# Attention and two dense blocks: other lists of all engines at the hand-over, and six weight pieces on VectorE

### Which function is being tuned?

```python
def _attn_ref(q, k, v, tau):                       # (4, 8, 576, 64)
    scores = scale * np.matmul(q, k.transpose(0, 1, 3, 2))
    thresh = np.max(scores, axis=-1, keepdims=True) - tau
    scores = np.where(scores >= thresh, scores, -1000000000.0)
    attn = np.exp(scores - np.max(scores, axis=-1, keepdims=True))
    attn = attn / (np.sum(attn, axis=-1, keepdims=True) + 1e-09)
    return np.matmul(attn, v)
def _moe_ref(x, w_in, w_out):                      # 2304 tokens, 512 -> 2048 -> 512
    h = x @ w_in
    sp = np.where(h > 20.0, h, np.log1p(np.exp(np.minimum(h, 20.0))))
    return (h * np.tanh(sp)) @ w_out
def _moe2_ref(x, w_a, w_b, w_out):                 # 512 -> 1536 -> 512
    return ((x @ w_a) * (x @ w_b)) @ w_out
# the attention output, as (2304, 512), goes through _moe_ref and then _moe2_ref
```

### Which lines change?

Between the last pair and the first dense steps the lists of TensorE, ScalarE, VectorE and GpSimd are put in another order. GpSimd makes two low weight pieces instead of three, and makes them ahead of the early normalisation of the last pair. VectorE makes the third ahead of the last `inverse`. The first two steps of ScalarE's first dense block (`ff1_block`) are moved in among the last transposes' evacuations and weight pieces. In the last chunk of the first dense block, six low weight pieces of the second block go from GpSimd to VectorE.

```diff
--- before.py
+++ after.py
@@ -141,7 +141,7 @@
         stage_of = [q % (4 if q < FEW else 2) for q in range(NW1 + NW2)]
         ORDER1 = [0, 2, 4, 6] + [n for f in range(4, NF1) for n in (2 * (f - 4) + 1, 2 * f)] + [2 * f + 1 for f in range(NF1 - 4, NF1)]
         PLACE1 = [ORDER1.index(n) for n in range(NW1)]
-        BY_POOL, AHEAD1, AHEAD2 = 3, 20, 6
+        BY_POOL, AHEAD1, AHEAD2 = 2, 20, 6
 
         def x_chunk(c):
 
@@ -438,20 +438,23 @@
             p = PAIRS - 1
             transpose(p - 1, 9)
             transpose(p - 1, 10)
-            for j in range(PIECES):
+            for j in range(3):
                 values(p - 1, j)
-                if j < 4:
-                    transpose(p, j)
+            transpose(p, 0)
+            transpose(p, 1)
+            for j in range(3, PIECES):
+                values(p - 1, j)
+            transpose(p, 2)
+            transpose(p, 3)
             h_step(0, 0, True)
-            transpose(p, 4)
-            transpose(p, 5)
-            transpose(p, 6)
+            for i in range(4, 7):
+                transpose(p, i)
             h_step(0, 1, True)
             transpose(p, 7)
             transpose(p, 8)
             values(p, 0)
+            values(p, 1)
             transpose(p, 9)
-            values(p, 1)
             transpose(p, 10)
             h_step(0, 2, True)
             for j in range(2, PIECES):
@@ -628,54 +631,38 @@
                 two_pairs(m)
             two_pairs(PAIRS - 2)
             p = PAIRS - 1
-            evacuate(p - 1, 9)
-            evacuate(p - 1, 10)
-            weight_hi(4)
-            weight_hi(5)
-            weight_hi(6)
-            for i in range(4):
-                evacuate(p, i)
-                weight_hi(7 + i)
-            x_out(p - 1)
-            exp_h(0, 0, True)
-            for i in range(4, 7):
-                evacuate(p, i)
-                weight_hi(7 + i)
-            for i in range(7, GROUPS):
-                evacuate(p, i)
             def g_hi_of(F, f, first):
                 act.wait_ge(s_g, F + 2)
                 if f > 3 or not first:
                     act.wait_ge(s_y, F - 3)
                 act.activation(g_hi1[f % 4][:], m_g[:], ACT.Copy).then_inc(s_gh, 1)
 
-            def ff1_chunk(c, first, last):
-
-                for f in range(NF1):
-                    F = NF1 * c + f
-                    act.wait_ge(s_n, F + 1)
-                    if f or not first:
-                        act.wait_ge(s_e, 2 * F)
-                    act.activation(m_r[:], m_n[f % 2][:], ACT.Ln, bias=2.0).then_inc(s_ln, 1)
-                    if f:
-                        g_hi_of(F - 1, f - 1, first)
-                    act.wait_ge(s_ln, F + 1)
-                    act.activation(m_r[:], m_r[:], ACT.Exp, scale=-1.0).then_inc(s_r, 1)
-                    if f == 0 and not first:
-                        y_out(c - 1)
-                    if f < NF1 - 1:
-                        exp_h(F + 1, f + 1)
-                    else:
-                        g_hi_of(F, f, first)
-                        if not last:
-                            exp_h(F + 1, 0)
-                    if f == 0 and first:
-                        for q in range(14, AHEAD1):
-                            weight_hi(q)
-                        x_out(PAIRS - 1)
-                    if first:
-                        if f and AHEAD1 + f - 1 < NW1:
-                            weight_hi(AHEAD1 + f - 1)
+            def ff1_block(c, f, first, last):
+
+                F = NF1 * c + f
+                act.wait_ge(s_n, F + 1)
+                if f or not first:
+                    act.wait_ge(s_e, 2 * F)
+                act.activation(m_r[:], m_n[f % 2][:], ACT.Ln, bias=2.0).then_inc(s_ln, 1)
+                if f:
+                    g_hi_of(F - 1, f - 1, first)
+                act.wait_ge(s_ln, F + 1)
+                act.activation(m_r[:], m_r[:], ACT.Exp, scale=-1.0).then_inc(s_r, 1)
+                if f == 0 and not first:
+                    y_out(c - 1)
+                if f < NF1 - 1:
+                    exp_h(F + 1, f + 1)
+                else:
+                    g_hi_of(F, f, first)
+                    if not last:
+                        exp_h(F + 1, 0)
+
+            def ff1_chunk(c, first, last, begin=0):
+
+                for f in range(begin, NF1):
+                    ff1_block(c, f, first, last)
+                    if first and AHEAD1 + f - begin < NW1:
+                        weight_hi(AHEAD1 + f - begin)
                     if last and f >= NF1 - 2 * AHEAD2 and f % 2 == 0:
                         weight_hi(NW1 + (f - NF1) // 2 + AHEAD2)
                     if f == NF1 - 2:
@@ -687,7 +674,41 @@
                 for d in range(KD):
                     act.activation(x_chunk(c)[:, d, :], YB[d][:, 0:CH], ACT.Copy).then_inc(s_yev, 1)
 
-            ff1_chunk(0, True, False)
+            evacuate(p - 1, 9)
+            evacuate(p - 1, 10)
+            weight_hi(4)
+            weight_hi(5)
+            evacuate(p, 0)
+            evacuate(p, 1)
+            weight_hi(6)
+            weight_hi(7)
+            x_out(p - 1)
+            evacuate(p, 2)
+            evacuate(p, 3)
+            weight_hi(8)
+            weight_hi(9)
+            exp_h(0, 0, True)
+            evacuate(p, 4)
+            evacuate(p, 5)
+            evacuate(p, 6)
+            weight_hi(10)
+            ff1_block(0, 0, True, False)
+            weight_hi(11)
+            weight_hi(12)
+            evacuate(p, 7)
+            evacuate(p, 8)
+            weight_hi(13)
+            weight_hi(14)
+            evacuate(p, 9)
+            evacuate(p, 10)
+            weight_hi(15)
+            weight_hi(16)
+            ff1_block(0, 1, True, False)
+            weight_hi(17)
+            weight_hi(18)
+            x_out(p)
+            weight_hi(19)
+            ff1_chunk(0, True, False, 2)
             with act.Fori(1, NCH - 1) as c:
                 ff1_chunk(c, False, False)
             ff1_chunk(NCH - 1, False, True)
@@ -847,8 +868,6 @@
             dve.wait_ge(s_tau, 16)
             for m in range(0, PAIRS, 2):
                 two_pairs(m)
-            inverse(PAIRS - 1, 1)
-
             def sub(o, a, b):
                 return dve.tensor_tensor(o, a, b, ALU.subtract)
 
@@ -895,12 +914,14 @@
                     dve.tensor_tensor(m_g[:], m_hn[:], m_e[:], ALU.mult).then_inc(s_g, 1)
                     if f < NF1 - 1:
                         hn_of(F + 1, f + 1)
-                    if first and f == 0:
-                        for q in range(14, AHEAD1):
+                    if first and f < 2:
+                        for q in range(11, 17) if f == 0 else range(17, AHEAD1):
                             weight_lo(q)
                     g_lo_of(F, f)
-                    if first and f and AHEAD1 + f - 1 < NW1:
-                        weight_lo(AHEAD1 + f - 1)
+                    if first and f > 1 and AHEAD1 + f - 2 < NW1:
+                        weight_lo(AHEAD1 + f - 2)
+                    if last and f >= NF1 - 2 * AHEAD2 and f % 2 == 0:
+                        weight_lo(NW1 + (f - NF1) // 2 + AHEAD2)
                     if f == NF1 - 2:
                         x_lo_of(0 if last else c + 1, c + 1)
                 if not last:
@@ -911,17 +932,19 @@
 
             def weight_lo(q):
                 dve.wait_ge(s_whi, q + 1)
-                sub(w_slot(ORDER1[q], 1), stage[stage_of[q]][:], w_slot(ORDER1[q], 0).bitcast(f32)).then_inc(s_wlo, 1)
-
+                at = ORDER1[q] if q < NW1 else q
+                sub(w_slot(at, 1), stage[stage_of[q]][:], w_slot(at, 0).bitcast(f32)).then_inc(s_wlo, 1)
+
+            dve.wait_ge(s_wlo, BY_POOL)
+            weight_lo(2)
+            inverse(PAIRS - 1, 1)
             x_lo_of(0, 0)
-            dve.wait_ge(s_wlo, BY_POOL)
-            for q in range(BY_POOL, 11):
+            for q in range(3, 10):
                 weight_lo(q)
             guard_u(0)
             n_of(0, 0)
             hn_of(0, 0)
-            for q in range(11, 14):
-                weight_lo(q)
+            weight_lo(10)
             ff1_chunk(0, True, False)
             with dve.Fori(1, NCH - 1) as c:
                 ff1_chunk(c, False, False)
@@ -1005,15 +1028,16 @@
                 normalise(m, 1)
                 sums(m + 1, 0)
                 split_lo(m + 2, 0)
+                if m == PAIRS - 2:
+                    for q in range(BY_POOL):
+                        weight_lo(q)
                 normalise(m + 1, 0)
                 split_lo(m + 2, 1)
-            for q in range(BY_POOL):
-                weight_lo(q)
             sums(PAIRS - 1, 1)
             normalise(PAIRS - 1, 1)
 
-            pool.wait_ge(s_wlo, NW1)
-            for q in range(NW1, NW1 + NW2):
+            pool.wait_ge(s_wlo, NW1 + AHEAD2)
+            for q in range(NW1 + AHEAD2, NW1 + NW2):
                 weight_lo(q)
 
 # ---- launch: numpy only lays the inputs out
```

### What did one profiled run look like?

The page is one execution under the profiler, slowest core; times in us unless marked ns, Lnnn a source line. Parts: engine busy times, 40 slices in busy tenths (PEclk is TensorE's granted clock), DMA queues, the critical chain, the costliest instruction groups (busy, mean ns, idle before and its releaser), DMA issues.

```text
span 1158.4 us, 18484 instructions
## 1 busy us (share of the span) xinstructions
PE 1126.7 (97%) x6648; PEld 1018.7 (88%) x6648; DVE 695.7 (60%) x1469; ACT 556.3 (48%) x1083; POOL 294.8 (25%) x347
## 2 busy tenths in 40 slices
PE   5999999998899999999999999999999999999998
PEld 4677777775799999999999999999999999999997
DVE  6999999996698888788787984321121221211211
ACT  4889888897555445454544554332121121211211
POOL 4899999997000000000000115620000000000000
PEclk9999999999999999999999999999999999999999
DMA  6333444333321000000000003310000000000000
GB/s 145 94 82 77 106 101 98 79 87 112 100 65 28 1 1 0 0 0 0 0 0 0 19 29 91 117 39 28 1 27 0 0 27 0 27 0 0 28 1 28
DMA packets 32044, 47.45 MB, mean 41 GB/s; under 512 B 5872, under 2 KB 15088, under 8 KB 31984
## 3 DMA queue, kind: packets, MB, share of 16 engines
q1 hardware_dynamic: 31504, 46.09, 15.1%
q10 hardware_dynamic: 480, 0.59, 0.2%
HBM read 41.94 MB, written 4.72 MB: 40 GB/s over the span
## 4 chain that ended last, share of the span: by engine, by line
PE 92%; DVE 4%; ACT 1%; DMA 1%; issue 1%; POOL 1%; ACTq 0%; DVEq 0%; POOLq 0%
PE XO L281 6%; PE YB L344 6%; PE YB L346 6%; PE YB L345 6%; PE HB L346 6%; PE HB L344 6%; PE HB L345 6%; PE PT L263 5%; PE AB L344 4%; PE OB L412 4%; PE BB L346 4%; PE OB L411 4%; PE AB L346 4%; PE AB L345 4%; PE BB L344 4%; PE BB L345 4%
## 5 line engine op out<-in xcount | busy, mean ns | idle before, releaser
L936 DVE TENSOR_TENSOR bc<-AB,bc 128x384 f32<-128x384 f32 x72 | 40.1, 557 | 260.7 <-ACT bc L703 260.7
L965 POOL TENSOR_TENSOR W<-stage,W 128x512 fp32r<-128x512 f32 x39 | 52.7, 1373 | 432.3 <-ACT W L492 432.2
L703 ACT ACTIVATE bc<-BB 128x384 f32<-128x384 f32 x72 | 35.3, 490 | 262.4 <-PE BB L346 259.4
L344 PE MATMUL YB<-g_hi,W 128*128 128x384 f32 x384 | 129.9, 338 | 4.9 <-DVE g_lo L853 4.9
L346 PE MATMUL YB<-g_hi,W 128*128 128x384 f32 x384 | 129.6, 337 | 0.0
L345 PE MATMUL YB<-g_lo,W 128*128 128x384 f32 x384 | 129.6, 337 | 0.0
L344 PE MATMUL HB<-x_hi,W 128*128 128x384 f32 x384 | 129.4, 337 | 0.0
L345 PE MATMUL HB<-x_lo,W 128*128 128x384 f32 x384 | 129.2, 336 | 0.0
L346 PE MATMUL HB<-x_hi,W 128*128 128x384 f32 x384 | 129.1, 336 | 0.0
L504 ACT ACTIVATE e_sb<-S,nmax 128x576 f32<-128x576 f32 x139 | 102.9, 742 | 20.5 <-DVE nmax L737 20.1
L737 DVE TENSOR_REDUCE nmax<-S 128x1 f32<-128x576 f32 x139 | 104.7, 753 | 10.1 <-PE S L240 5.4
(11 more groups left out here) (92 smaller groups left out, 2600.4 us busy)
## 6 DMA issues: line engine op xcount, KB each, us to landing
stage<-w SPq DMA_DIRECT2D x68, 256.0 KB, 2.7
qk_raw<-qkT SPq DMA_DIRECT2D x32, 288.0 KB, 4.0
v_sb<-v SPq DMA_DIRECT2D x16, 320.0 KB, 3.5
out<-xT SPq DMA_DIRECT2D x18, 256.0 KB, 2.6
qk_raw<-qkT SPq DMA_DIRECT2D x30, 144.0 KB, 3.4
qk_raw<-qkT SPq DMA_DIRECT2D x30, 128.0 KB, 3.9
qk_raw<-qkT SPq DMA_DIRECT2D x30, 16.0 KB, 3.6
qk_raw<-qkT ACTq DMA_DIRECT2D x2, 144.0 KB, 5.8
```

The costliest lines, as they stand in the source:

```text
L344: pe.matmul(o, w_hi, m_hi, start=first, stop=False)
L965: pool.tensor_tensor(w_slot(at, 1), stage[stage_of[q]][:], w_slot(at, 0).bitcast(f32), ALU.subtract).then_inc(s_wlo, 1)
```

### What were the times without the change?

| what | value |
|---|---|
| time, median of 3 runs | 1161.17 us (1160.11 to 1162.51) |
| the profiled execution: its time, its span | 1160.23 us, 1158.4 us |
| TensorE, VectorE, ScalarE, GpSimd busy | 97%, 60%, 48%, 25% |
| TensorE clock granted, 280 to 285 us | 0.66 of full speed |
| TensorE clock granted, 300 to 310 us | 0.87 of full speed |
| TensorE busy, 275 to 280 us | 1.90 of 5 us |
| TensorE busy, 300 to 310 us | 5.54 of 10 us |
| TensorE idle for `g_lo`, 600 to 800 us | 0.5 us, once |

### What did the forecast say?

TensorE was taken as the bound; 8 us from the hand-over and 0.5 from the last chunk gave 1161.2 - 8.5 = 1152.7 us, 8 times in 10 between 1149.5 and 1158.0 us.

### Did it help?

New time over old: 0.9897, so faster.

| | before | after |
|---|---|---|
| time, median of four executions | 1160.64 us | 1148.93 us |
| ratio after to before, 95% interval | | 0.9897 (0.9884 to 0.9911) |
| profiled execution: time, span | 1160.23, 1158.4 us | 1148.08, 1146.3 us |
| TensorE idle, 262 to 312 us (50 us less its busy time) | 8.87 us | 2.28 us |
| first up-projection starts | 284.99 us | 278.63 us |

The change saves 11.7 us of the median, 1.0%. The forecast was 1152.7 us with a range down to 1149.5: the direction was right, and the gain is larger than the range allowed. One of the four executions of the changed kernel took 1383.51 us at a mean clock of 0.75, and it is left out of the ratio.

What follows compares the result with a forecast made beforehand.

Steps and rivals of the forecast that it cites:

- What bounds the kernel: TensorE, busy for 97% of the span; only idle and slow-clock time at the attention-to-dense hand-over, about 11.5 us, is winnable.
- The first wait and its cause: TensorE idle 3.10 us ahead of a transpose, from GpSimd's three low pieces; late normalisations to start about 4 us sooner.
- The second wait: TensorE idle 4.46 us ahead of the first down-projection, which was to start near 300 instead of 307.9 us.
- The sum: Hand-over from attention to dense blocks: of about 11.5 us idle and slow-clock time, 8 us expected back.
- new small waits: Same hand-over stretch: 3.5 us of the 11.5 left as not won.
- The small gaps before: TensorE's smaller gaps from 270 to 312 us, put at some 1.0 us in all.
- The forecast's own walk: New lists followed by durations: first dense product near 280 instead of 285 us, first down-projection near 300 instead of 307.9.
- the slow opening of the down-projection: Behind the second gap, matmuls of twice their usual length, costing about 1.5 us in all.
- The last chunk: VectorE no longer competes with GpSimd there; TensorE's wait of 0.5 us goes, so 0.5 us more gain.
- The way to a slower kernel: Six low pieces on VectorE, evacuations behind weight pieces; lagging transfers keep the down-projection waiting, third slow-clock stretch: 1164 us; slower 0.06.

### Why the gain was 11.7 us and not 8.5

The main cause is that TensorE lost two long waits and the slow clock behind each. Between 262 and 312 us its idle time fell from 8.87 to 2.28 us, which is 6.6 us. Behind the first wait, eight transposes and sixteen value matmuls had taken 4.99 us at the low clock, where the same matmuls took 3.41 us just ahead of it: 1.6 us. The down-projection behind the second wait took 1.4 us less (3.47 against 2.08 us for its 12 matmuls). That is 9.6 of the 11.7 us.

- **What bounds the kernel: right.** The forecast said that TensorE is the bound and that only its idle and slow time around the hand-over can be won, about 11.5 us. Nearly all of the change lies there.
- **The first wait and its cause: right, but not the only way to close it.** This wait of 3.10 us ahead of a transpose near 277 us was said to come from three low weight pieces on GpSimd, which held back the stage buffers, the transfers and ScalarE's list; the late normalisations behind them were said to start 4 us sooner. They started at 272.96 instead of 276.81 us. With those pieces alone put early in the kernel before, the wait fell from 3.10 to 0.91 us and the time by 4.0 us. With them alone put back in the changed kernel, the time rose by 4.2 us, but mainly by another wait: 0.62 us ahead of the transposes, 2.25 us for the late normalisation, and the slow clock behind. So the other new lists too take most of the wait of 3.10 us away. The forecast named one of them, the evacuations standing behind two pieces instead of three. Put back alone, that order cost 0.3 us, which these times cannot tell from nothing; how much is its work and how much that of TensorE's new list isn't shown.
- **The second wait: its end too late, its cause left out.** This one is of 4.46 us, ahead of the first down-projection. The forecast followed the lists to a first down-projection at about 300 us; it came at 297.59. And it told of no reason why that wait should go, beyond the earlier transfers, which aren't it: with GpSimd's pieces alone early the wait was still 3.83 us. The reason is the place of ScalarE's first dense block. Before, it stood behind the last evacuation, VectorE's low pieces stood behind that block, the next transfer (3.42 us) behind those pieces, and the copy of the values and the block's first result `g` behind that transfer. With the block alone put back behind the last evacuations the wait was 4.96 us, the clock fell again and the time was 5.1 us longer, the most of any part. With the block early and GpSimd's pieces late there was no such wait. The early block alone, in the kernel before, wasn't tried.
- **The sum: the step that failed.** Of 11.5 us of idle and slow-clock time the forecast took back only 8 and left 3.5 for new small waits, a size without a reason. Only 2.28 us of waits stayed, 0.96 of it (0.32 and 0.64) had stood there before, and the one new wait is of 1.32 us; so the term was 1.2 us too large. The small gaps before came to 1.31 us (0.33, 0.64 and 0.34), not to 1.0. With both clock losses gone this stretch gave 9.6 us and not 8. The forecast's own walk did not bear out the 8 either: 307.9 less 300 is 7.9 us, and the slow opening of the down-projection, which it put at some 1.5 us, comes behind that point and has to be added, which makes 9.4.
- **A gain not counted: fewer turns on TensorE.** The changed list puts values and transposes in groups. With the alternating list put back the kernel took 1149.60 us, 0.7 more. The forecast had no term for it.
- **The last chunk: right in kind, too small to be timed.** The forecast gave 0.5 us to six low weight pieces that go from GpSimd to VectorE in the last chunk of the first dense block. TensorE's wait of 0.5 us is gone from the trace. With the six pieces put back on GpSimd the wait was back, but the kernel took 1148.60 us, no more than the changed one.
- **The way to a slower kernel did not occur.** The forecast feared six low weight pieces on VectorE ahead of the first low part of `g`. They do stand there, as six did in the kernel before, and VectorE waited 2.08 us for one of them; yet that low part was done by 295.0 us, 2.6 us before it was needed.

The three parts that show in the times, put back one at a time, cost 4.2, 5.1 and 0.7 us, together 10.0 of 11.7; since parts overlap, that sum is a check and no proof. The remaining 1.7 us belong to no run. The last chunk's 0.5 us is in it by the trace. The profiled execution of the changed kernel was also ahead by about 0.7 us already at 262 us, and that is no part of the change: in three of the eight profiled kernels, the one before among them, the clock was 0.73 to 0.78 from 35 to 40 us, and they reach the same value matmul at 272.30 to 272.65 us; the five with a clock of 1.00 there, one of them the kernel before with GpSimd's and VectorE's early pieces alone, reach it at 271.30 to 271.77. Whether the medians hold such a difference wasn't tried.

### What carries over to other kernels?

Where the engines work off fixed lists and share a few stage buffers, follow the circle (low piece made, buffer free, transfer, high piece, what stands behind it in that list) past the place where the wait is seen: here a block of 1.5 us behind the wrong neighbours cost 5 us. Put buffer-freeing work of a lesser engine into its idle time ahead of long work, and look what else stands behind it in its own list: here moving it won at both ends. See whether the first block of the next stage can go ahead of the last items of the old one. When a walk along the lists gives a time for an event, add the slow-clock time behind that event and take the sum as it stands, instead of trimming it by feel; count turns between kinds of matmul as well.

### What did the runs show of the hardware?

- **Turns on TensorE cost time with nothing waiting.** Going between values (tiles of 128\*64) and transposes or up-projections (128\*128) cost about 0.16 us a turn: the stretch with 9 turns took 7.95 us, the same work with 3 took 7.00. The Trainium skill, TensorEngine Tiling (Array Packing), Key Properties, says that a change of tiling mode drains TensorE; the two timelines agree with it, though they can't show that a drain is the reason.
- **The clock fell behind waits of which none is longer than 2.25 us.** With GpSimd's pieces late in the changed kernel TensorE waited 0.62, 2.25 and 0.64 us, and the clock stood at 0.51 to 0.50 from 287 to 290 us. It stayed at 1.00 around a wait of 1.32 us (the changed kernel), and around waits of 0.91 and 0.64 us (the kernel before with the early pieces alone).
- **GpSimd was held up beside VectorE, and VectorE beside GpSimd.** GpSimd's normalisation of the tail took 3.16 us at 272.96 us in the changed kernel, and 0.82 us for the pair before; the first ran while VectorE made the low part of the first chunk's input (1.74 us) and weight pieces. With the last chunk's pieces on GpSimd, VectorE's operation on `m_u` took 1.65 us beside such a piece, and 0.55 us otherwise. The Trainium skill, SBUF — State Buffer, Who interferes with whom, says that a VectorE instruction with two SBUF inputs contends with a GpSimd instruction that reads SBUF. Both VectorE operations have two such inputs (the second reads `m_u` twice), and this case agrees. VectorE's masking, which reads one large input from PSUM and one from SBUF, took its usual 0.81 us beside a GpSimd weight piece, at 265.36 us; `m_hn`, with one input in PSUM, wasn't seen beside GpSimd.
